# Token product of two batches by seven block products, with the sums of the token matrices made in the attention

## The chip, the core and the metric

One core of a Trainium2 chip runs the whole program in one launch. The metric is the device time in microseconds. TensorE (PE) multiplies, VectorE (DVE), ScalarE (ACT) and GpSimd (POOL) work on tiles in SBUF; VectorE and ScalarE also on PSUM, where TensorE puts its results. SyncE (SP) issues all the DMAs.

## The reference

Three blocks follow each other on 2 batches of 768 tokens with 512 channels.

```python
# attention, 8 heads of 64; banded mask with 8 global and 96 local positions
x = softmax(q @ k.T / 8 + bias, masked) @ v            # [2, 768, 512]
# block 1
theta = x @ w_theta                                    # 512 x 512
zr, zi = x * cos(theta), x * sin(theta)
y = einsum('ts,bsd->btd', w_tok_r, zr) + einsum('ts,bsd->btd', w_tok_i, zi)   # 768 x 768 each
u = x + y
v = u + relu(u @ w_ch)                                 # 512 x 512
# block 2
h = relu(v @ w_in)                                     # 512 x 1024
out = (h * sigmoid(conv3_over_tokens(h, conv_w))) @ w_out
```

## The kernel before

Each engine has a written-out queue of its own and works through it strictly in order; semaphores join the queues. A matrix of float32 is split into a high and a low part of type fp32r, and a product is three matmuls: high x high, high x low, low x high. So every operand of the large products needs a copy (the high part) and a subtraction (the low part).

Stages, in TensorE's order:

- *Attention.* 48 units of a pair of heads and 128 query rows. VectorE takes maxima, ScalarE exponentials and copies of transposed rows, TensorE the products. SP loads q and k of a pair (`load_qk`) and v (`load_v`), each when the pair before has been used. GpSimd has the splits of w_theta and of the first two row blocks of the token matrices (`split_rows`), once the biases are ready.
- *Theta product*, 12 tiles t of 128 tokens: `x_tile` (transpose), `high_x` on ScalarE, `low_x` on VectorE, `theta` on TensorE (12 matmuls of 512 columns), `turns` on ScalarE, `angles` on VectorE, `clamp` on GpSimd, `trigs` on ScalarE (absolute value, two sines), `weigh` on VectorE (times x), `high_z` on ScalarE, `low_z` on GpSimd. `TRIG_AT` says behind which theta tiles the six z blocks of batch 0 are made; those of batch 1 are made beside the token product.
- *Token product*, 12 tiles s (6 of each batch): `mix_tokens(s)` is 6 blocks x 2 (real, imaginary) x 3 = 36 matmuls of 512 columns. Row block s of the two token matrices is loaded (`load_w_tok`, 768 KB), split by `high_rows` on ScalarE and `low_rows` on VectorE, and `add_y` adds the result to x. Both batches load and split the same rows.
- From tile 6 on, the channel product is woven in: `transpose_u(c)`, `high_u`, `low_u`, `mix_channels(c, j)`, `add_mix`, `high_v`, `low_v`, for c of four half batches and j of four channel blocks. w_ch is loaded after the last theta tile; ScalarE makes its high and GpSimd its low half.
- `hidden(n)` (12 matmuls of 386 columns), the convolution and the gate, then `output`; the last 24 hidden products alternate with output products.

Lines: theta, channel and hidden products all run at the helper's L452; scores L470, transposed rows L483, weighted v L498, x transposes L509; the token product is L591, u transposes L605, output L649. `clamp` is L373, `low_z` L378, w_ch's low half L389, `low_v` L401, w_out's low half L408; `trigs` L772 to L776; `high_z` L782; `angles` L1030 and L1033, `weigh` L1129, `low_rows` L1135, `add_y` L1140, `low_u` L1159; SP's `load_qk` L226, `load_v` L237, `load_w_tok` L244.

Of the kernel before, what the change touches and what calls it, by code (L numbers as in the profile page):

```python
# [30 lines left out]
def build(nc, q, k, v, qk_laid, v_laid, counts, w_theta, w_tok, w_ch, w_in, conv_w, w_out, out):  # L31
# [21 lines left out]
    with ctx:  # L53
# [18 lines left out]
        wT = [at("wT0", [P, 2, 2 * NT, P], F32R, 41), at("wT1", [P, 2, 2 * NT, P], F32R, 53)]  # L72
        wrows = at("wrows", [P, 2, 2 * NT, P], F32, 65)
# [3 lines left out]
        def att(name, shape, dt):  # L77
# [23 lines left out]
        assert a0 <= 173, a0  # L101
# [23 lines left out]
        z = [at("z0", [P, NT, 2, 2, C], F32R, 125), at("z1", [P, NT, 2, 2, C], F32R, 77)]  # L125
# [8 lines left out]
        vT = [at("vT0", [P, 2, CB, S], F32R, 125), at("vT1", [P, 2, CB, S], F32R, 77)]  # L134
        winraw = at("winraw", [P, 2, F], F32, 149)
        uT = at("uT", [P, 2, CB, HALF], F32R, 157)
        vtmp = at("vtmp", [P, 2, HALF], F32, 169)
        win = at("win", [P, 2, CB, F], F32R, 173)
# [4 lines left out]
        h_sb = at("h_sb", [P, 2, 2, HC + 2], F32, 101)  # L143
        gf = at("gf", [P, 2, HALF], F32, 113.25)
        ob = at("ob", [P, 3, C], F32, 117)
# [10 lines left out]
            r_step r_ready trig_ready trig_step zf_ready z_hi z_lo wrows_in0 wrows_in1 w_early w_hi w_lo y_ready  # L156
# [9 lines left out]
            theta_read, k_ready, r_step, r_ready, trig_ready, trig_step, zf_ready, z_hi, z_lo, wrows_in0,  # L166
            wrows_in1, w_early, w_hi, w_lo, y_ready, u_ready, winraw_in0, winraw_in1, win_high, win_ready, ut_ready,
# [4 lines left out]
        qk_in, v_in, wrows_in = [qk_in0, qk_in1, qk_in2], [v_in0, v_in1], [wrows_in0, wrows_in1]  # L172
# [10 lines left out]
        Y_BANK = [bank[6], bank[7]]  # L183
# [5 lines left out]
        def u_bank(c):  # L189
            return [bank[0], bank[1], bank[4], bank[5]] if c < 3 else [bank[0], bank[1], bank[0], bank[1]]  # L190
# [28 lines left out]
        def _(sp):  # L219
# [63 lines left out]
            for s in range(4, 9):  # L283
                load_w_tok(s)
# [30 lines left out]
        def _(pool):  # L315
# [69 lines left out]
            for n in range(NT, TT):  # L385
                low_z(n)
# [893 lines left out]
```

## Time and profile before

| | us |
|---|---|
| median of 3 runs (lowest, highest) | 412.71 (412.51, 413.0) |
| the profiled execution, whole | 412.85 |
| its span in the profile | 411.1 |
| TensorE busy | 404.7 |
| VectorE, ScalarE, GpSimd busy | 214.4, 215.9, 129.9 |
| token product, 432 matmuls, sum of single durations | 99.3 |

Single durations of matmuls overlap each other, so the length of a piece in the chain divided by its count is the pace of a matmul; the mean duration of one is longer. Spans on GpSimd are rough. The granted clock stands at full speed in every slice of the page.

### The profile page before, as it was taken

What the parts mean: (1) busy time and instruction counts of PE and PEld (TensorE: products, weight loads), DVE (VectorE), ACT (ScalarE), POOL (GpSimd) and SP (SyncE); (2) the same over time, 40 slices, a digit from 0 to 9 for tenths busy, and PEclk for the clock granted to TensorE, in tenths of its full rate; (3) what the DMA queues carried; (4) which work ended last, traced back from release to release, by engine and by line L of the source; (5) the groups of instructions that cost most, each with busy time, mean ns of one, the idle gap of its engine ahead of it and who ended that gap; (6) DMA issues with size and microseconds to landing.
All of it is one profiled execution on the core that took longest, in us unless ns stands there. A gap on an engine that the chain in (4) does not pass through costs nothing.

```text
span 411.1 us, 6208 instructions
## 1 busy us (share of the span) xinstructions
PE 404.7 (98%) x2268; PEld 349.0 (85%) x2268; DVE 214.4 (52%) x577; ACT 215.9 (53%) x414; POOL 129.9 (32%) x106
## 2 busy tenths in 40 slices
PE   7999999999999999999999999999999999999996
PEld 3888888888788788888898888999999898999985
DVE  5866666665788734537453251477543443434320
ACT  3766666674778546564342320378563635544431
POOL 2293000000266722248412410147653221212120
PEclk9999999999999999999999999999999999999999
DMA  7954442340000322333530000202100200010022
GB/s 253 416 217 158 159 143 93 82 153 4 0 1 2 102 78 77 85 141 125 186 129 1 2 0 0 104 0 53 51 2 0 78 1 1 16 63 2 0 77 77
DMA packets 12271, 32.17 MB, mean 78 GB/s; under 512 B 4176, under 2 KB 4432, under 8 KB 12240
## 3 DMA queue, kind: packets, MB, share of 16 engines
q1 hardware_dynamic: 12240, 31.77, 22.6%
q8 instruction: 18, 0.29, 0.3%
q14 instruction: 13, 0.11, 0.1%
HBM read 28.62 MB, written 3.15 MB: 77 GB/s over the span
## 4 chain that ended last, share of the span: by engine, by line
PE 95%; DVE 2%; issue 2%; ACT 1%; ACTq 0%
PE bank L452 30%; PE bank L591 24%; PE bank L649 16%; PE bank L498 9%; PE bank L470 6%; PE bank L483 6%; PE bank L605 1%; PE bank L562 1%; PE bank L509 1%; DVE xT L1022 0%; ACT trig L776 0%; DVE bank L1030 0%; DVE trig L1129 0%; ACT xT L725 0%; ACT trig L772 0%
## 5 line engine op out<-in xcount | busy, mean ns | idle before, releaser
L591 PE MATMUL bank<-z,wT 128*128 128x512 f32 x432 | 99.3, 390 | 0.0
L591 PEld LDWEIGHTS bank<-z,wT 128*128 128x128 f32 x432 | 80.8, 188 | 16.6
L452 PE MATMUL bank<-vT,win 128*128 128x386 f32 x384 | 73.3, 340 | 0.0
L452 PEld LDWEIGHTS bank<-vT,win 128*128 128x128 f32 x384 | 68.4, 188 | 1.8
L649 PE MATMUL bank<-wout,g 128*128 128x512 f32 x288 | 69.6, 390 | 0.0
L649 PEld LDWEIGHTS bank<-wout,g 128*128 128x128 f32 x288 | 53.9, 188 | 9.7
L1206 DVE SCALAR_TENSOR_TENSOR bank<-h_sb,convw,bank 128x384 f32<-128x384 f32 x32 | 19.9, 623 | 66.7 <-ACT bank L865 66.7
L859 ACT ACTIVATE h_sb<-bank 128x386 f32<-128x386 f32 x32 | 15.8, 494 | 74.0 <-PE bank L452 72.9
L414 POOL TENSOR_TENSOR g<-gf,g 128x384 fp32r<-128x384 f32 x32 | 32.5, 1017 | 68.0 <-ACT g L879 68.0
L498 PE MATMUL bank<-v_sb,pT 128*128 128x65 f32 x352 | 44.6, 268 | 0.0
L498 PEld LDWEIGHTS bank<-v_sb,pT 128*128 128x128 f32 x352 | 43.1, 192 | 0.0
L719 ACT ACTIVATE pT<-bank 128x512 f32<-128x512 f32 (+1 forms) x48 | 27.0, 562 | 25.9 <-PE bank L483 25.9
L708 ACT ACTIVATE pr<-biased,small 128x232 f32<-128x232 f32 (+1 forms) x96 | 39.6, 463 | 1.3 <-DVE small L992 1.3
L378 POOL TENSOR_TENSOR z<-trig,z 128x1024 fp32r<-128x1024 f32 x12 | 29.4, 2452 | 30.8 <-ACT z L782 30.8
L452 PE MATMUL bank<-wth,xT 128*128 128x512 f32 x144 | 36.2, 400 | 0.9 <-DVE xT L1022 0.8
L401 POOL TENSOR_TENSOR vT<-vtmp,vT 128x384 fp32r<-128x384 f32 x16 | 16.3, 1018 | 64.4 <-ACT vT L818 64.2
L763 ACT ACTIVATE wT<-wrows 128x1536 fp32r<-128x1536 f32 x10 | 14.9, 1489 | 41.2 <-PE bank L591 41.2
L1140 DVE TENSOR_TENSOR x<-bank,x 128x512 f32<-128x512 f32 x12 | 8.3, 692 | 53.4 <-PE bank L591 53.4
L373 POOL TENSOR_SCALAR th_r<-th_r 128x512 f32<-128x512 f32 x12 | 9.4, 781 | 83.7 <-DVE th_r L1033 83.7
L452 PE MATMUL bank<-uT,wch 128*128 128x384 f32 x192 | 35.4, 335 | 0.0
L452 PEld LDWEIGHTS bank<-uT,wch 128*128 128x128 f32 x192 | 33.7, 188 | 0.4
L992 DVE CUSTOM_DVE_ANT_0 biased<-bank,bias 128x232 f32<-128x232 f32 (+1 forms) x96 | 32.6, 378 | 1.2 <-PE bank L470 0.9
(77 smaller groups left out, 501.8 us busy)
## 6 DMA issues: line engine op xcount, KB each, us to landing
wrows<-w_tok_laid SPq DMA_DIRECT2D x12, 768.0 KB, 4.4
v_sb<-v_laid SPq DMA_DIRECT2D x8, 780.0 KB, 4.6
qk_sb<-qk_laid SPq DMA_DIRECT2D x7, 792.0 KB, 4.3
out<-ob SPq DMA_DIRECT2D x12, 256.0 KB, 2.2
winraw<-w_in_in SPq DMA_DIRECT2D x4, 512.0 KB, 3.8
woutraw<-w_out_in SPq DMA_DIRECT2D x8, 256.0 KB, 2.7
wthraw<-w_theta_in SPq DMA_DIRECT2D x1, 1024.0 KB, 12.1
wchraw<-w_ch_in SPq DMA_DIRECT2D x1, 1024.0 KB, 5.1
```

Of the source, the lines that this page charges most:

```text
L378: pool.tensor_tensor(z[b][:, i, 1], trig[:, n % 2], z[b][:, i, 0].bitcast(F32), ALU.subtract)\
L414: pool.tensor_tensor(g[c % 2][:, 1, f, :], gf[:, n % 2, :], g[c % 2][:, 0, f, :].bitcast(F32), ALU.subtract).then_inc(g_lo, 1)
L452: last = pe.matmul(dst, w[a], m[b], start=(i == 0 and j == 0), stop=(i == n - 1 and j == 2))
L470: last = pe.matmul(S_BANK[u % 2][:, h, cols], qk_sb[rows, p % 3, i * P:(i + 1) * P], qk_sb[rows, p % 3, S + c0:S + c1], start=True, stop=True)
L483: last = pe.transpose(PT_BANK[u % 2][:, slot * P:(slot + 1) * P], pr[:, u % 2, h, cols], ident[:])
L498: last = pe.matmul(O_BANK[u % 2][:, h * OW:(h + 1) * OW], pT[:, u % 2, slot * P:(slot + 1) * P], v_sb[:, pp, i, chunk, h, :], start=(chunk ...
L591: last = pe.matmul(Y_BANK[s % 2][:], wT[s % 2][:, hi, ri * NT + blk, :], z[b][:, blk, lo, ri, :], start=(blk == 0 and ri == 0 and j == 0), ...
L649: last = pe.matmul(OUT_BANK[t % 4][:], g[c % 2][:, hi, f, i * P:(i + 1) * P], wout[:, lo, f, :], start=(f == 0 and j == 0), stop=(f == FB ...
L708: last = act.activation(pr[:, u % 2, h, cols], biased[:, u % 2, h, cols], ACT.Exp, bias=small[:, u % 2, 2 + h:3 + h], scale=-1.0)
L719: act.activation(d, src, ACT.Copy).then_inc(pt_copied, 1)
L992: dve.tensor_tensor_reduce(biased[:, u % 2, h, cols], S_BANK[u % 2][:, h, cols], bias[:, h0 + h, :] if i else bias0[:, h0 + h, :], -SCALE, ...
L1206: dve.scalar_tensor_tensor(out=c, in0=h[:, 1:HALF + 1], scalar=convw[:, 1, f:f + 1], in1=c, op0=ALU.mult, op1=ALU.add).then_inc(conv_step, 1)
```

## The change

The two token matrices and the two batches are taken as one 2 x 2 block product. A has the rows of tokens 0 to 383 and 384 to 767, and the real and imaginary matrix side by side: A11 = w_r0, A12 = w_i0, A21 = w_r1, A22 = w_i1. B has B11, B12 = zr of batch 0 and 1, and B21, B22 = zi of batch 0 and 1. Strassen's scheme makes the four blocks of the result from seven products (k = 0 to 6) instead of eight. Each has 3 tiles (`NI`) of 18 matmuls. A result tile is added to or subtracted from one or two tiles of x.

- *Sums of A.* GpSimd's `prepare(i)`, three times in the attention, replaces `split_rows`. The operands of k = 0 and 1 stay in SBUF (`a_ops`, 6 slots); those of k = 2 to 6 go through two `stage` buffers to a DRAM tensor `a_kept` (15 parts of 768 KB), written by SP between the loads of the attention, and are read back into slots 0 to 3 from tile 6 on. w_theta is split between the second and the third `prepare`. The row loads and splits beside the token product (`load_w_tok`, `high_rows`, `low_rows`) are gone.
- *Sums of B.* VectorE makes `own_difference` (zi - zr of batch 0), `other_difference` (zr - zi of batch 1) and `sums`. ScalarE and VectorE convert B for k = 2 to 6 (`high_b`, `low_b`), in the two sides of `b_ops` by turns. `high_z` and `low_z` are left for batch 0 alone; the first waits until all sums of A are made and stored, since its tile lies over the raw rows and the stage.
- `add_y` has one or two additions a tile, 36 in all for 12 before.
- The order of the half batches in the channel product is 1, 2, 0, 3 (`MIXED`); win, winraw, vT, uT, h_sb and ob have other places, the last channel products and transposes stand elsewhere among the hidden products.

```diff
+        ADDS = (((1, ALU.add), (3, ALU.subtract)), ((1, ALU.add), (0, ALU.add)), ((2, ALU.add), (0, ALU.subtract)),
+                ((2, ALU.add), (3, ALU.add)), ((0, ALU.add), (3, ALU.add)), ((0, ALU.add),), ((3, ALU.add),))
+        B_RAW = (zi[1], zd, zr[0], zi[0], zr[1])
+        MIXED = (1, 2, 0, 3)
...
@@ SP
+            def load_w_raw(i):
+                if i >= 2:
+                    sp.wait_ge(staged, 5 * (i - 1))
+                for half in range(2):
+                    sp.dma_start(w_raw[:, i % 2, half]..., w_tok[i + NI * half]...).then_inc(w_raw_in[i % 2], 16)
+            def store_a(m):
+                i, part = divmod(m, 5)
+                sp.wait_ge(staged, m + 1)
+                sp.dma_start(a_kept[NI * part + i], stage[:, m % 2].bitcast(F32)).then_inc(stored_a[m % 2], 16)
             def banded():
-                for p in range(2, NP):
+                kept = 0
+                for p, count in zip(range(2, NP), (0, 3, 2, 3, 2, 5)):
                     if p + 1 < NP:
                         load_qk(p + 1)
                     load_v(p)
+                    for m in range(kept, kept + count):
+                        store_a(m)
+                        if m == 4:
+                            load_w_raw(2)
+                    kept += count
...
+            def load_a(n):
+                if n == 0:
+                    for m in range(2):
+                        sp.wait_ge(stored_a[m], 16 * ((NK + 1 - m) // 2))
+                sp.wait_ge(y_ready, n + 1 if n < 4 else n + 3)
+                sp.dma_start(a_ops[:, n % 4]..., a_kept[n]).then_inc(a_in[n % 4], 16)
@@ GpSimd
+            def prepare(i):
+                (w_r0, w_i0), (w_r1, w_i1) = ([w_raw[:, i % 2, half, ri] for ri in range(2)] for half in range(2))
+                pool.wait_ge(w_raw_in[i % 2], 32 * (i // 2 + 1))
+                steps = 13 * i
+                def step(ins):
+                    nonlocal steps
+                    ins.then_inc(prep_step, 1)
+                    steps += 1
+                    pool.wait_ge(prep_step, steps)
+                def whole(dst, a):
+                    step(pool.tensor_copy(dst[0], a))
+                    return pool.tensor_tensor(dst[1], a, dst[0].bitcast(F32), ALU.subtract)
+                def summed(dst, a, b, op):
+                    step(pool.tensor_tensor(w_sum[:], a, b, op))
+                    return whole(dst, w_sum[:])
+                def kept(part):
+                    m = 5 * i + part
+                    if m >= 2:
+                        pool.wait_ge(stored_a[m % 2], 16 * (m // 2))
+                    if part:
+                        pool.wait_ge(staged, m)
+                    return [stage[:, m % 2, half] for half in range(2)]
...
+                step(summed(resident(i), w_r1, w_i1, ALU.add))
+                whole(resident(NI + i), w_i1)
+                summed(kept(0), w_r0, w_i0, ALU.add).then_inc(staged, 1)
+                whole(kept(1), w_r0).then_inc(staged, 1)
+                summed(kept(2), w_r0, w_i1, ALU.add).then_inc(staged, 1)
+                summed(kept(3), w_i0, w_i1, ALU.subtract).then_inc(staged, 1)
+                summed(kept(4), w_r1, w_r0, ALU.subtract).then_inc(staged, 1)
             def banded():
                 pool.wait_ge(bias_ready, H)
+                prepare(0)
+                prepare(1)
                 split_w_theta()
-                for s in range(2):
-                    split_rows(s)
+                prepare(2)
@@ TensorE
             def mix_tokens(s):
+                k, i = divmod(s, NI)
+                side, slot = b_side(k), a_slot(s)
...
+                if k >= 2:
+                    n = s - 2 * NI
+                    pe.wait_ge(a_in[n % 4], 16 * (n // 4 + 1))
+                    pe.wait_ge(u_ready, n + 1 if n < 2 else s - 1)
+                for blk in range(NT):
+                    if k == 0 and i == 0:
+                        pe.wait_ge(z_lo, blk + 1)
+                    if k >= 2 and i == 0 and blk % 2 == 0:
+                        pe.wait_ge(b_lo, NI * (k - 2) + blk // 2 + 1)
+                    for j, (hi, lo) in enumerate(((0, 0), (0, 1), (1, 0))):
+                        last = pe.matmul(y_bank(s)[:], a_ops[:, slot, hi, blk, :], b_ops[:, side, blk, lo, :], ...)
@@ TensorE, order
-            for s in range(NT):
+            for s in range(2 * NI + 1):
                 mix_tokens(s)
             transpose_u(0)
-            mix_tokens(6)
+            mix_tokens(7)
             mix_channels(0, 0)
             mix_channels(0, 1)
-            mix_tokens(7)
+            mix_tokens(8)
             mix_channels(0, 2)
             mix_channels(0, 3)
+            for s in range(9, 13):
+                mix_tokens(s)
...
@@ ScalarE
             def high_z(n):
-                act.wait_ge(zf_ready, n + 1)
-                act.activation(z[b][:, i, 0], trig[:, n % 2], ACT.Copy).then_inc(z_hi, 1)
+                act.wait_ge(d_ready, n + 1)
+                if n == 0:
+                    act.wait_ge(staged, NK)
+                    for m in range(2):
+                        act.wait_ge(stored_a[m], 16 * ((NK + 1 - m) // 2))
+                act.activation(b_ops[:, :, n, 0, :], zraw[:, 0:2, n, :], ACT.Copy).then_inc(z_hi, 1)
@@ VectorE
             def angles(t):
                 dve.wait_ge(k_ready, t + 1)
+                if t == 4:
+                    dve.wait_ge(staged, NK)
...
+            def own_difference(i):
+                dve.wait_ge(zf_ready, i + 1)
+                dve.tensor_tensor(z_diff[:, i, :], zi[0][:, i, :], zr[0][:, i, :], ALU.subtract).then_inc(d_ready, 1)
+            def sums(two):
+                blks = slice(2 * two, 2 * two + 2)
+                for dst, a in ((zr[1], zr[0]), (zr[0], zi[1]), (zi[0], zi[1])):
+                    dve.tensor_tensor(dst[:, blks, :], a[:, blks, :], dst[:, blks, :], ALU.add).then_inc(t_ready, 1)
+            for blk in range(NT):
+                weigh(NT + blk)
+                other_difference(blk)
+                if blk >= NI:
+                    add_y(blk - NI)
+            dve.wait_ge(t_ready, NT)
+            for two in range(NI):
+                low_b(2, two)
+                add_y(NI + two)
+                sums(two)
+            for two in range(NI):
+                low_b(3, two)
+            add_y(6)
             low_u(0)
```

## Rows read from the trace of the kernel before

**Rows 1.** The page: busy time (span, instructions) and the chain that ended last.
```profile
PE 404.7 (98%) x2268; PEld 349.0 (85%) x2268; DVE 214.4 (52%) x577; ACT 215.9 (53%) x414; POOL 129.9 (32%) x106
...
PE 95%; DVE 2%; issue 2%; ACT 1%; ACTq 0%
```

**Rows 2.** The chain that ended last in time: start us, length us, engine, result, line.
```profile
1.54 3.59 PE bank L562 x8
...
98.33 3.01 PE bank L452 x12
...
111.99 3.04 PE bank L452 x12
...
137.35 48.96 PE bank L591 x216
...
276.43 16.83 PE bank L452 x96
```

**Rows 3.** GpSimd in order of time: start us, duration us, line, operation, tiles, idle before.
```profile
18.00 1.89 POOL L339 CAST wth<-wthraw 128x2048 fp32r<-128x2048 f32 x1 [14.58 <-DVE bias L970]
19.98 4.53 POOL L341 TENSOR_TENSOR wth<-wthraw,wth 128x2048 fp32r<-128x2048 f32 x1
24.46 1.46 POOL L345 CAST wT<-wrows 128x1536 fp32r<-128x1536 f32 x1
...
103.51 0.62 POOL L373 TENSOR_SCALAR th_r<-th_r 128x512 f32<-128x512 f32 x1 [69.14 <-DVE th_r L1033]
...
140.10 2.40 POOL L378 TENSOR_TENSOR z<-trig,z 128x1024 fp32r<-128x1024 f32 x1
...
187.17 4.63 POOL L389 TENSOR_TENSOR wch<-wchraw,wch 128x2048 fp32r<-128x2048 f32 x1
```

**Rows 4.** Stretches: PE, PEld, DVE, ACT, POOL busy (instructions), clock, DMA share, GB/s.
```profile
18.00:34.00 16.00, 16.00 (x128) 12.94 (x128) 10.94 (x63) 11.08 (x27) 15.75 (x6) 1.00 0.62 226
34.00:60.00 26.00, 26.00 (x210) 21.60 (x210) 16.76 (x96) 17.95 (x43) 0.37 (x1) 1.00 0.44 148
...
112.00:137.00 25.00, 24.91 (x120) 20.24 (x121) 21.15 (x28) 19.25 (x33) 17.44 (x14) 1.00 0.00 1
...
293.00:390.00 97.00, 97.00 (x488) 88.47 (x487) 39.54 (x70) 48.26 (x102) 30.20 (x29) 1.00 0.06 20
```

**Rows 5.** GpSimd's groups by form: busy us, mean ns of one.
```profile
L408 POOL TENSOR_TENSOR wout<-woutraw,wout 128x512 fp32r<-128x512 f32 x8 | 10.3, 1291 | 0.0
```

**Rows 6.** The tile `wrows` (768 KB a load): from issue to landing.
```profile
DMA to landing us min/median/max: 4.2/4.4/15.4
```

**Rows 7.** SP's issues in order of time.
```profile
5.87 1.41 SPq L244 DMA_DIRECT2D wrows<-w_tok_laid  x2
...
31.84 0.33 SPq L237 DMA_DIRECT2D v_sb<-v_laid  x1
...
65.70 11.61 SPq L237 DMA_DIRECT2D v_sb<-v_laid  x2
```

**Rows 8.** ScalarE in order of time, the first operation of `trigs(0)`.
```profile
105.56 0.63 ACT L772 ACTIVATE trig<-th_r 128x512 f32<-128x512 f32 x1
```

**Rows 9.** VectorE in order of time.
```profile
108.78 1.23 DVE L1129 TENSOR_TENSOR trig<-trig,x 128x1024 f32<-128x1024 f32 x1 [1.54 <-ACT trig L776]
109.92 0.69 DVE L1030 SCALAR_TENSOR_TENSOR bank<-th_k,bank 128x512 f32<-128x512 int32 x1
...
140.62 2.96 DVE L1129 TENSOR_TENSOR trig<-trig,x 128x1024 f32<-128x1024 f32 x1 [1.19 <-ACT trig L776]
...
187.88 5.54 DVE L1135 TENSOR_TENSOR wT<-wrows,wT 128x1536 fp32r<-128x1536 f32 x1 [0.83 <-ACT wT L763]
193.34 1.94 DVE L1159 TENSOR_TENSOR uT<-bank,uT 128x384 fp32r<-128x384 f32 x4
...
197.40 1.76 DVE L1135 TENSOR_TENSOR wT<-wrows,wT 128x1536 fp32r<-128x1536 f32 x1 [0.83 <-ACT wT L763]
```

More of the change, by code:

```diff
@@ L28, with build @@
 PI_BELOW = 3.1415925
-def build(nc, q, k, v, qk_laid, v_laid, counts, w_theta, w_tok, w_ch, w_in, conv_w, w_out, out):
+def build(nc, q, k, v, qk_laid, v_laid, counts, w_theta, w_tok, w_ch, w_in, conv_w, w_out, a_kept, out):
     B, H, S, D = q.shape
@@ L263, in general @@
                                              .rearrange("(t p) d -> p t d", p=P)).then_inc(g_in, 16)
+                for m in range(NK):
+                    store_a(m)
+                    if m == 4:
+                        load_w_raw(2)
             load_first_qk()
@@ L363, in general @@
                 pool.iota(gcnt[:, 1, :], pattern=[[1, S]], base=0, channel_multiplier=0).then_inc(g_counts, 1)
+                prepare(0)
+                prepare(1)
                 split_w_theta()
-                for s in range(2):
-                    split_rows(s)
+                prepare(2)
             choose(pool, banded, general)
@@ new lines, in mix_tokens @@
+                for blk in range(NT):
[4 more added lines that the diff above has]
+                    for j, (hi, lo) in enumerate(((0, 0), (0, 1), (1, 0))):
+                        last = pe.matmul(y_bank(s)[:], a_ops[:, slot, hi, blk, :], b_ops[:, side, blk, lo, :],
+                                         start=(blk == 0 and j == 0), stop=(blk == NT - 1 and j == 2))
@@ L631, in hidden @@
                 cols = slice(0, HC) if half == 0 else slice(S - HC, S)
-                product(H_BANK[n % 2][:, 0:HC], [([win[:, part, blk, f * P:(f + 1) * P] for part in range(2)],
+                product(H_BANK[n % 2][:, 0:HC], [([win[blk][:, part, f * P:(f + 1) * P] for part in range(2)],
                                                   [vT[b][:, part, blk, cols] for part in range(2)])
@@ L1148, in _ @@
                     weigh(TRIG_AT[t])
-            for m in range(NT):
-                if m >= 1:
-                    add_y(m - 1)
-                    low_rows(m + 1)
-                weigh(NT + m)
+                    own_difference(TRIG_AT[t])
+            for blk in range(NT):
[3 more added lines that the diff above has]
+                    add_y(blk - NI)
             def low_u(c, blks=range(CB)):
```

387 lines of the change are left out of this document (196 added, 191 removed).

## The prediction

> **What bounds the kernel now.** I read the busy table first: TensorE works in 98% of the span, every other engine at most 53%, and the chain that ended last is 95% TensorE [rows 1]. So a matmul taken away pays at once, as long as nothing else comes late. The chain in time gives the places: attention to 98.3, theta product to 137.35, token product from there, its first six tiles in one piece of 48.96 us [rows 2]. I then read GpSimd in time: it works from 18.0 on splits, and the operation at 103.51 is the first after 69 us of waiting [rows 3], while in the theta stage VectorE is busy 21.15 of 25 us [rows 4]. Those two are where the change puts its work.
>
> **What goes.** The token product shrinks from 432 to 7 x 3 x 6 x 3 = 378 matmuls of 512 columns. 216 of them take 48.96 us in one piece [rows 2], 0.2267 each: 54 fewer are **-12.3 us** (a tile of 18 is 4.08). The row splits on ScalarE (10 `high_rows`) and VectorE (10 `low_rows`) go too; 15 conversions of B on each take their place.
>
> **GpSimd, the large added term.** Each of three `prepare(i)` issues, counted from the diff, 5 sums, 7 copies and 7 subtractions of 128x768: 12 two-input operations and 7 one-input ones. A two-input operation takes 1.29 us at 512 and 2.40 at 1024 elements, so about 1.85 at 768; a cast takes 1.46 at 1536 and 1.89 at 2048, so about 0.82 at 768; a dependent step starts 0.09 after the end of its releaser (19.98 less 18.00 less 1.89) [rows 3, 5]. With 17 such waits one prepare is 12 x 1.85 + 7 x 0.82 + 17 x 0.09 = 29.4 us, three are 88.3, and w_theta's split adds 6.5 (1.89 + 0.09 + 4.53) [rows 3]. The only form that no row shows is the sum into plain float32. Its bounds are a cast's 0.82 and a subtraction's 1.85; it has two inputs, so I take 1.85; 15 of them at 0.82 would save 15.5 us.
>
> GpSimd's start moves from 18.0 to about 21.7: the first raw rows stand in the queue where the first two old loads stood (issued at 5.9 to 6.6), and the slowest of those landed after 15.4 us [rows 6, 7]. Two `stage` slots go to memory by SP, whose queue holds each store behind a `load_v`. Store 0 waits for nothing but its data (34.0, `load_v(3)` passed at 31.84 [rows 7]); a landing of 768 KB took 4.2 to 15.4 us, 4.4 in the median [rows 6], which I take. So slot 0 is awaited 1.6 us, and the same happens once in every prepare (after each two parts of 4.8 and 2.8 us): 4.9 in all. GpSimd ends at 21.7 + 88.3 + 6.5 + 4.9 = **121.4**. w_theta's split is done at about 90, before 98.33, and costs nothing.
>
> SP's other queue: `load_v(6)` stands behind store 7 (about 74.4) where it went at 65.7 [rows 7]; it lands near 80, two us after pair 6 wants it. Attention may end 2 us later, but that time is swallowed by what follows.
>
> **What waits for GpSimd at 121.4.** `clamp(0)` is queued behind `prepare(2)`. ScalarE's `trigs(0)` waits for it, and behind `trigs(0)` stand `turns(2)` and `high_x(4)`; VectorE's `weigh(0)` stands before `angles(2)`. TensorE can do theta(0) to (3), then has nothing. Before, `trigs(0)` began at 105.56 [rows 8]; now at 121.4 + 0.6 = 122.0. VectorE has one more operation (`own_difference`, 0.6) ahead of `angles(2)`. So theta(4), at 111.99 [rows 2], comes at about 129.0: **+17.0**. The last store lands at 125.8, before `high_z(0)` at 127, and `angles(4)` comes later than 121.4, so these two new waits cost nothing more; with a landing over 5.6 us they would.
>
> The remaining theta tiles run at TensorE's pace with VectorE at 21.15 of 25 us [rows 4]; five more differences of 0.6 make 24.2, with queues in which a tile's slack is small. Bounds 0 and 3: I take **+1.0**. TensorE has also stood for some 13 us before theta(4). In this trace the first eight 512-column matmuls after the start took 3.59 us, 0.449 each, against 0.253 in a theta tile (3.04 for 12) [rows 2], though the granted clock reads 1.00 there: about the pace of the 1.2 GHz level. Ten such matmuls are **+2.0** (bounds 0 and 4.5). The Trainium skill, "TensorE: Matmul & The Clock Gate" (Part 1: The HAM clock gate), says that an idle window takes the array back to 1.2 GHz. By that rule every later standstill of the kind would pay again; it is a rival below.
>
> The token product starts at 137.35 + 20.0 = 157.35.
>
>
> **The token product.** Offsets from its start, M. `high_z(5)` now waits for a difference, and `low_z(5)`, before ending at 142.50 [rows 3], M+5.15, ends at M+5.75; block 5 was wanted at 3.4 in a tile that is now half as long. Tile 0 ends at 6.4: **+2.4**. Tiles 1 to 5 run on to 26.9.
>
> Tile 6 is the first whose B (side 1) must be converted anew, and this is VectorE's chain. A 1024-wide operation goes from start to start in 1.14 (108.78 to 109.92), a 512-wide one takes 0.69, some 0.6 in a row [rows 9]. From M+5.75 (`weigh(6)` behind `low_z(5)`, as the 2.96 us one at 140.62 was held to 143.58 by GpSimd's operation until 142.50 [rows 3, 9]): six weigh and difference pairs 10.5, `add_y` 0 to 4 with two additions each 6.2, `low_b` three 3.4, `sums(0)` and `sums(1)` 6.9: M+32.7. In it falls w_ch's low half on GpSimd, 4.63 us: before, VectorE's two-SBUF-input operation beside it took 5.54 instead of 1.76 [rows 3, 9]. All sums are of that kind; I add 4.2 (bounds 0 and 4.6): M+36.9. The Trainium skill, "SBUF — State Buffer" (Who interferes with whom), puts it as a lock: a VectorE operation with two SBUF inputs and a GpSimd one that reads SBUF shut each other out whole, and whichever comes first holds. By that rule the term could also be 0, if VectorE's run of sums holds the port; the rows show GpSimd as the holder in both cases.
> In attention I cost GpSimd's new company at nothing: while it was busy 15.75 of 16 us, VectorE's 63 operations took 0.174 us each, and 96 took 0.175 in the 26 us after, when it was idle [rows 4].
>
> TensorE wants blocks 4 and 5 of tile 6 at 29.6, so tile 6 ends at 38.3 instead of 31.0: **+7.3**. `transpose_u(0)` and tile 7 follow to 43.7. `mix_channels(0,0)` wants `low_u(0)`, and that stands behind `add_y(5)`, `sums(2)`, three `low_b(3)`, `add_y(6)`: 36.9 + 1.2 + 3.4 + 3.4 + 1.2 + 1.9 (four at 0.49 [rows 9]) = 48.0. **+4.4**. From here VectorE owes 5 us of additions and conversions per 8 us pair of tiles and TensorE leads again: `low_b(4)` to `low_b(6)` are done 8 us before their tiles, loads of 768 KB land in about 4.4 us and are issued three tiles ahead, w_in's four blocks end at M+121.6 on GpSimd against `hidden(0)` at M+129.6. Those cost nothing.
>
> In `hidden(0)` to `(8)` the second transposes and `mix_channels(3,0)` now follow their VectorE steps within 2.8 us rather than behind other products, and ScalarE, with some 2.1 us of work per step (48.26 busy in 97 us, a step of hidden and output taking 4.2 there [rows 4]) and w_out's conversion on top, meets five products of 2.1 in a row (eight in 16.83 [rows 2]): **+2.5**, bounds 0 and 6. After that the kernel is as before.
>
> **Sum.** Span 411.1 - 12.3 + 17.0 + 1.0 + 2.0 + 2.4 + 7.3 + 4.4 + 2.5 = **435.4 us**. The profiled execution took 412.85 with that span, 1.75 around it: 437.15; it lay 0.14 over the median: **437.0**.
>
> **Rivals.**
> 1. *Other side: the saved matmuls stand alone.* Its point is GpSimd's end: free by 103.5, it lets `clamp(0)` be on time; and VectorE must hide its additions as well. Then 412.7 - 12.3 = 400.4; with the waits of the token stage still there, 417. For it: GpSimd waited 69 us there [rows 3]. Against: 94.8 us of counted work begin at 21.7. It would need operations a fifth cheaper than their rows and VectorE's chain hidden as well. The limit for "faster" is a total of stalls under 12 us. Chance 0.04.
> 2. *Cheap sums.* The 15 sums cost what a cast does: GpSimd ends at 105.9, TensorE never stands long: 437.0 - 15.5 - 2.0 = 419.5. For it: no row shows the form. Against: every two-input row has one price per element. 0.07.
> 3. *VectorE's chain hides.* `low_b(2)` and `low_u(0)` do not come late, because GpSimd takes the port in gaps and the longer theta stage lets VectorE run ahead: 437.0 - 11.7 = 425.3. Against: `weigh` needs `trigs(6)`, behind the last theta tile. 0.09.
> 4. *Half speed again.* TensorE stands two or three times within tile 6 and before `mix_channels(0,0)`, for 3 to 5 us each. If it goes back to 0.449 us per matmul after each, as at the start [rows 2], that is 2 us each: 443. For it: the row of the start; against: nothing in this trace stands that long later. (It is the same rule of "TensorE: Matmul & The Clock Gate".) 0.10.
> 5. *Stores land late.* A write of 768 KB to memory beside loads, at twice 4.4 us, holds GpSimd three times 4.4 longer and the last store gates `high_z(0)`: 437 + 16 = 453. For it: `wrows` once took 15.4 under full queues [rows 6]; against: after 30 us the queues are mostly empty. 0.05.
> 6. The forecast, with its terms off by a few us each: 430 to 443. 0.65.
>
> **Numbers.** The likeliest is the forecast, 437.0. The range takes in rivals 3 and 4 and part of 2: 420 to 447. A difference of 0.2%, 0.8 us, is about what a measurement of this kernel can tell from none. Only rival 1 is faster, and not all of it: 0.04; same 0.01; slower 0.95.
>
> **What would show it.** 378 token matmuls near 0.227 us; 36 two-input and 21 one-input GpSimd operations of 768, at 1.85 and 0.82; `clamp(0)` near 121; TensorE idle from about 113 to 129, then slow matmuls; waits on `b_ops` in tile 6 and on `uT` before the first channel product; a VectorE sum held some 4 us beside w_ch's split. The forecast is wrong if GpSimd's sums are cheap, if `clamp(0)` comes before 110, or if VectorE is idle while tile 6 waits.

## The result: 440.03 us, and the profile after

| | us |
|---|---|
| changed kernel, median of 4 runs (lowest, highest) | 440.03 (439.04, 442.04) |
| kernel before on the same chip, median of 4 | 412.61 (412.5, 413.0) |
| ratio, with 95% interval | 1.0669 (1.0627 to 1.0711) |
| predicted | 437.0 (420 to 447), slower 0.95 |
| profiled execution, whole; its span | 440.78; 438.8 (before 411.1) |

The time lies 3 us above the forecast, inside the range. Its largest term is right in size and wrong in cause; most of what follows is about that.

From the page of the changed kernel: busy time, the clock in 40 slices, and the chain that ended last. They answer to [rows 1].

```profile
PE 415.0 (95%) x2214; PEld 355.0 (81%) x2214; DVE 253.1 (58%) x627; ACT 212.7 (48%) x413; POOL 190.2 (43%) x153
...
PEclk9999999655799998997999999999999999999999
...
PE 78%; DVE 12%; issue 6%; ACT 3%; ACTq 0%
```

TensorE is busy 10.3 us longer though it has 54 matmuls fewer. Read that against the clock: three slices of 11 us, from 77 to 110 us, stand at 6, 5 and 5 tenths, where the page before had full speed everywhere. Work at half clock counts as busy, so the busy table alone hides it.

TensorE of the changed kernel in order of time (start us, length us, operation, idle before); it answers to [rows 2]:

```profile
77.00 0.66 PE L555 MATMUL bank<-ident,pr 128*128 128x128 f32 x4
80.60 1.04 PE L570 MATMUL bank<-v_sb,pT 128*128 128x65 f32 x4 [2.94 <-issue]
...
83.55 1.81 PE L570 MATMUL bank<-v_sb,pT 128*128 128x65 f32 x8
...
116.71 2.97 PE L524 MATMUL bank<-wth,xT 128*128 128x512 f32 x12 [0.18 <-DVE xT L1097]
...
131.05 3.04 PE L524 MATMUL bank<-wth,xT 128*128 128x512 f32 x12 [1.33 <-DVE xT L1097]
...
150.24 3.02 PE L524 MATMUL bank<-wth,xT 128*128 128x512 f32 x12 [2.44 <-DVE xT L1097]
...
159.62 3.56 PE L664 MATMUL bank<-b_ops,a_ops 128*128 128x512 f32 x15
165.65 24.35 PE L664 MATMUL bank<-b_ops,a_ops 128*128 128x512 f32 x99 [2.46 <-POOL b_ops L456]
191.65 1.67 PE L664 MATMUL bank<-b_ops,a_ops 128*128 128x512 f32 x6 [1.65 <-DVE b_ops L1228]
...
197.38 2.93 PE L664 MATMUL bank<-b_ops,a_ops 128*128 128x512 f32 x6 [4.07 <-DVE b_ops L1228]
...
208.54 4.40 PE L524 MATMUL bank<-uT,wch 128*128 128x384 f32 x24 [1.21 <-DVE uT L1259]
```

From these the account by stages, beside [rows 2]:

| from | to | before | after | difference |
|---|---|---|---|---|
| start | theta(0) | 98.33 | 116.71 | +18.4 |
| theta(0) | theta(4) | 13.66 | 14.34 | +0.7 |
| theta(4) | token product (M) | 25.36 | 28.57 | +3.2 |
| M | end of the span | 273.75 | 279.2 | +5.4 |

They sum to the 27.7 us between the spans. Two thirds lie in the attention, where the forecast had "2 us later, but swallowed". Stretches of the changed kernel (PE, PEld, DVE, ACT, POOL busy with instructions, clock, DMA share, GB/s):

```profile
60.00:78.00 18.00, 17.66 (x140) 14.36 (x140) 11.87 (x68) 11.74 (x29) 16.57 (x12) 1.00 0.68 260
81.00:90.00 9.00, 9.00 (x40) 7.28 (x41) 3.45 (x18) 2.70 (x6) 8.86 (x5) 0.50 0.55 199
100.00:112.00 12.00, 12.00 (x56) 10.15 (x53) 4.23 (x22) 4.64 (x10) 10.98 (x8) 0.50 0.49 198
116.00:118.00 2.00, 1.82 (x11) 1.51 (x11) 1.29 (x5) 0.38 (x1) 0.99 (x1) 1.00 0.12 49
...
166.00:172.00 6.00, 6.00 (x21) 4.75 (x20) 5.90 (x7) 5.04 (x9) 0.00 (x0) 0.72 0.38 131
```

Up to 78 us the granted clock is 1.00 (2.4 GHz). After the 2.94 us in which TensorE stood it is 0.50 (1.2 GHz), and it stays there for over 30 us with TensorE busy 9.00 of 9 and 12.00 of 12 us. Eight products with v take 1.81 us there; they take 1.00 at full clock.

What TensorE stood for is on SP's queue (start us, length us, issues):

```profile
63.88 8.26 SPq L276 DMA_DIRECT2D a_kept<-stage  x3
72.18 0.43 SPq L253 DMA_DIRECT2D qk_sb<-qk_laid  x1
72.66 0.91 SPq L264 DMA_DIRECT2D v_sb<-v_laid  x1
```

Three stores come one after another, the last held until GpSimd has made its part; only then may `load_qk(7)` and `load_v(6)` (L264) go, 7 us later than at 65.70 in [rows 7]. v lands near 80.5.

GpSimd in order of time, which answers to [rows 3]:

```profile
22.18 1.81 POOL L402 TENSOR_TENSOR w_sum<-w_raw 128x768 f32<-128x768 f32 x1 [18.76 <-DMA w_raw<-w_tok_laid]
24.06 0.82 POOL L398 CAST a_ops<-w_sum 128x768 fp32r<-128x768 f32 x1
24.96 1.82 POOL L399 TENSOR_TENSOR a_ops<-w_sum,a_ops 128x768 fp32r<-128x768 f32 x1
...
115.17 1.82 POOL L399 TENSOR_TENSOR stage<-w_sum,stage 128x768 fp32r<-128x768 f32 x1
121.86 0.61 POOL L452 TENSOR_SCALAR th_r<-th_r 128x512 f32<-128x512 f32 x1 [4.86 <-DVE th_r L1110]
...
144.42 3.29 POOL L456 TENSOR_TENSOR b_ops<-zraw,b_ops 128x1024 fp32r<-128x1024 f32 x1
...
183.32 4.92 POOL L465 TENSOR_TENSOR wch<-wchraw,wch 128x2048 fp32r<-128x2048 f32 x1 [17.72 <-ACT wch L886]
```

Every price is as predicted (1.81 for 1.85, 0.82 for 0.82, the sum no cheaper than the subtraction); the end is 117.0 for 121.4, earlier mostly by shorter waits for `stage` slots. Read the bracket of `clamp(0)` (L452): `clamp(0)` did *not* wait for GpSimd's queue, as the forecast had it. GpSimd had been free for 4.86 us and waited for VectorE, because the slow attention had moved theta(0) to 116.71. So this trace does not show the predicted wait at all. The last two rows are taken up with VectorE's, further down.

### The profile page after: what moved, and what is told of

It is laid out like the page before. It is cut to its first block, busy times and chain, and to the rows that moved or that the text cites. A ratio compares the mean times of both kernels' runs of the same rounds, so it can differ in the third digit from the quotient of the medians.

```text
span 438.8 us, 6260 instructions
## 1 busy us (share of the span) xinstructions
PE 415.0 (95%) x2214; PEld 355.0 (81%) x2214; DVE 253.1 (58%) x627; ACT 212.7 (48%) x413; POOL 190.2 (43%) x153
## 4 chain that ended last, share of the span: by engine, by line
PE 78%; DVE 12%; issue 6%; ACT 3%; ACTq 0%
PE bank L524 25%; PE bank L721 15%; PE bank L664 12%; PE bank L570 10%; PE bank L555 7%; PE bank L542 7%; DVE zraw L1209 3%; DVE zraw L1223 2%; DVE x L1238 2%; DVE b_ops L1228 1%; PE bank L634 1%; PE bank L677 1%; ACT trig L846 1%; DVE uT L1259 1%; DVE xT L1097 1%
## 5 line engine op out<-in xcount | busy, mean ns | idle before, releaser
L664 PE MATMUL bank<-b_ops,a_ops 128*128 128x512 f32 x378 | 92.0, 402 | 8.2 <-DVE b_ops L1228 5.7
L664 PEld LDWEIGHTS bank<-b_ops,a_ops 128*128 128x128 f32 x378 | 72.7, 194 | 24.5 <-DVE b_ops L1228 6.6
L570 PE MATMUL bank<-v_sb,pT 128*128 128x65 f32 x352 | 52.4, 298 | 2.9 <-issue 2.9
L570 PEld LDWEIGHTS bank<-v_sb,pT 128*128 128x128 f32 x352 | 51.3, 223 | 3.1 <-issue 3.1
L1238 DVE TENSOR_TENSOR x<-x,bank 128x512 f32<-128x512 f32 x36 | 23.3, 682 | 26.6 <-PE bank L664 26.6
L402 POOL TENSOR_TENSOR w_sum<-w_raw 128x768 f32<-128x768 f32 x15 | 27.2, 1814 | 21.6 <-DMA w_raw<-w_tok_laid 18.8
L524 PEld LDWEIGHTS bank<-wth,xT 128*128 128x128 f32 x144 | 26.1, 188 | 10.8 <-DVE xT L1097 5.3
L542 PE MATMUL bank<-qk_sb 64*128 64x232 f32 (+1 forms) x192 | 33.9, 435 | 0.3 <-DVE small L1067 0.3
```

Source lines behind the costliest of these rows:

```text
L402: step(pool.tensor_tensor(w_sum[:], a, b, op))
L524: last = pe.matmul(dst, w[a], m[b], start=(i == 0 and j == 0), stop=(i == n - 1 and j == 2))
L542: last = pe.matmul(S_BANK[u % 2][:, h, cols], qk_sb[rows, p % 3, i * P:(i + 1) * P], qk_sb[rows, p % 3, S + c0:S + c1], start=True, stop=True)
L570: last = pe.matmul(O_BANK[u % 2][:, h * OW:(h + 1) * OW], pT[:, u % 2, slot * P:(slot + 1) * P], v_sb[:, pp, i, chunk, h, :], start=(chunk ...
L664: last = pe.matmul(y_bank(s)[:], a_ops[:, slot, hi, blk, :], b_ops[:, side, blk, lo, :], start=(blk == 0 and j == 0), stop=(blk == NT - 1 ...
L1238: last = dve.tensor_tensor(xt, xt, y_bank(s)[:], op)
```

## The experiments

Two theories compete for the 17 to 18 us ahead of the token stage. *Clock*: the late v makes TensorE stand, and the half clock behind it is the whole loss. *GpSimd*: its end near 117 is the loss, whatever the attention does. Both may hold, one over the other.

**e1: v ahead of the store.** SP's store counts between the loads, nothing else:

```diff
-                for p, count in zip(range(2, NP), (0, 3, 2, 3, 2, 5)):
+                for p, count in zip(range(2, NP), (0, 3, 2, 2, 3, 5)):
```

> The changed kernel, only SP's order altered: load_qk(7) and load_v(6) go ahead of store 7 instead of behind it (counts 0, 3, 2, 2, 3, 5). Theory: the late v made TensorE stand 2.9 us at 77.7, its clock fell to half, and the second half of the attention ran at half pace (attention ends at 116.7 instead of 98.3). With v in time the granted clock stays at 1.00, the theta product starts near 98.5, and GpSimd's end (117.0) becomes the limit as I had predicted: trigs(0) at 117.6, theta(4) at about 124.7 instead of 131.05, and a second fall of the clock while TensorE stands before theta(4): 440.0 - 6.4 + 0 to 2.5 = 433.5 to 436. Rival A: GpSimd's end is no limit, all of the loss in front of the token product was the clock: 440.0 - 18.4 = 421.5. Rival B: the clock fell for another reason than the stall (the longer work on other engines, the stores): it falls again and the time stays at 439 to 440.

Measured 439.44 (438.07 to 440.73), ratio 1.065 (1.0618 to 1.0682): no gain. TensorE's rows, then GpSimd's:

```profile
98.52 3.00 PE L524 MATMUL bank<-wth,xT 128*128 128x512 f32 x12 [0.18 <-DVE xT L1097]
...
126.70 5.01 PE L524 MATMUL bank<-wth,xT 128*128 128x512 f32 x12 [15.12 <-DVE xT L1097]
131.90 2.99 PE L524 MATMUL bank<-wth,xT 128*128 128x512 f32 x12
...
147.53 4.60 PE L524 MATMUL bank<-wth,xT 128*128 128x512 f32 x12 [2.44 <-DVE xT L1097]
```
```profile
117.13 1.80 POOL L399 TENSOR_TENSOR stage<-w_sum,stage 128x768 fp32r<-128x768 f32 x1
118.90 1.19 POOL L452 TENSOR_SCALAR th_r<-th_r 128x512 f32<-128x512 f32 x2
```

The attention is repaired (98.52), and now the predicted picture stands there: `clamp(0)` right behind GpSimd's last subtraction (118.90), TensorE standing 15.12 us before theta(4), and twelve matmuls in 5.01 instead of 2.99, the +2.0 for the restart that I had forecast. The two limits lie over each other; taking the first away shows the second at almost the same height. The expected gain of a few us did not come: GpSimd ended 1.9 us later than in the changed kernel, and theta(9), after a wait of the same 2.44, ran slowly here (4.60) and not there (3.02). The time alone would fit rival B (439 to 440); the rows rule it out, since the attention runs at full pace to its end.

**e3: the stall alone, in the kernel before.**

```diff
-                    sp.wait_ge(o_ready, NT * (p - 1))
+                    sp.wait_ge(o_ready, NT * (p if p == 6 else p - 1))
```

> The kernel before, one wait altered: load_v(6) waits for unit 35 instead of unit 29 to be done, so that v of pair 6 is issued at 77.0 instead of 65.7 and lands some 3 us after pair 6 wants it. Nothing of the change is in it. Theory: TensorE stands about 3 us at 78, and the clock then stays at half to the end of the attention, as in the changed kernel: 412.7 + 3 + 15 = 431 (428 to 433). Rival: the stall costs what it lasts: 416 (415 to 417), and the granted clock stays at 1.00.

Measured 427.25 (427.1 to 427.4), ratio 1.0356 (1.0335 to 1.0377): +14.6 us for a stand of 3.52, just under the expected 428 to 433. TensorE, then stretches:

```profile
81.62 1.09 PE L498 MATMUL bank<-v_sb,pT 128*128 128x65 f32 x4 [3.52 <-issue]
...
112.89 2.99 PE L452 MATMUL bank<-wth,xT 128*128 128x512 f32 x12 [0.18 <-DVE xT L1022]
```
```profile
82.00:90.00 8.00, 8.00 (x36) 6.58 (x35) 2.69 (x14) 2.70 (x6) 0.00 (x0) 0.50 0.84 221
90.00:104.00 14.00, 14.00 (x63) 11.37 (x62) 5.63 (x31) 4.95 (x12) 0.00 (x0) 0.50 0.01 4
```

Nothing of the change is in this kernel: GpSimd is idle (0.00) and from 90 us the DMAs are quiet (4 GB/s), yet the clock is 0.50. So GpSimd's work did not bring it down, and traffic does not hold it there. The loads were still running while TensorE stood, so this run alone leaves them as a rival; e4 takes it up.

**e4: TensorE works while it waits for v.** In the changed kernel, with v as late as it is:

```diff
+                if u >= 2:
+                    pe.wait_ge(x_done, u - 1)
+                if u == 6 * NT:
+                    for _ in range(14):
+                        pe.matmul(O_BANK[u % 2], idle[:, 0:P], idle[:], start=True, stop=True)
                 if i == 0:
                     pe.wait_ge(v_in[pp], 16 * (p // 2 + 1))
-                if u >= 2:
-                    pe.wait_ge(x_done, u - 1)
```

> The changed kernel with 14 idle matmuls of 512 columns (about 3 us) on TensorE just ahead of its wait for v of pair 6; v comes as late as before. Theory (a stall lets the clock fall): the clock stays at 1.00, the attention ends at about 101, GpSimd's end at 117 is the limit: as the run with v in time, 433.5 to 436. Rival (the late v costs by itself, or the clock falls for another reason): 439 to 441.

The wait for `x_done` only moves ahead, because the filling matmuls write the same bank. Measured 438.35 (438.26, 438.44), ratio 1.0625 (1.0604 to 1.0646). TensorE, then a stretch:

```profile
78.38 2.97 PE L566 MATMUL bank<-idle 128*128 128x512 bf16 x13
82.25 0.66 PE L573 MATMUL bank<-v_sb,pT 128*128 128x65 f32 x4 [0.90 <-DMA v_sb<-v_laid]
...
102.70 2.99 PE L524 MATMUL bank<-wth,xT 128*128 128x512 f32 x12 [0.18 <-DVE xT L1100]
...
125.83 4.90 PE L524 MATMUL bank<-wth,xT 128*128 128x512 f32 x12 [10.09 <-DVE xT L1100]
```
```profile
98.00:112.00 14.00, 13.82 (x88) 12.04 (x87) 7.73 (x20) 5.17 (x11) 12.64 (x10) 1.00 0.43 170
```

With v as late as before (here 82.25, there 80.60) but the wait filled, the granted clock stays at 1.00 and the attention ends at 102.70, 14 us before the changed kernel's. From 78 to 82 us the DMAs move 374 GB/s here as there, so the traffic is not what lets the clock fall: it is the standing, not the lateness of v. The time is nearly the same again (above the expected 433.5 to 436), because theta(4) still waits 10.09 for GpSimd; it comes 5.2 us sooner than in the changed kernel, and two slow tiles (4.90 at theta(4), 4.60 at theta(9), for 3.0) take most of that back.

Behind the rows, the rule: the Trainium skill, "TensorE: Matmul & The Clock Gate" (Part 1: The HAM clock gate), says that an idle TensorE is put back to 1.2 GHz; this trace agrees (0.50 behind 2.94 and 3.52 us). It also has the clock come back with sustained work; in the attention's small products it did not for over 20 us of unbroken busy time, where the 512-column products of the theta stage had it back within one tile (5.01, then 2.99 in e1).

**e5: GpSimd shorter, on top of e1.** The stored parts of the second and third `prepare` use the first 384 of 768 columns; the other half of those parts is left out.

```diff
+                n = SB // 2 if i else SB
-                summed(kept(0), w_r0, w_i0, ALU.add).then_inc(staged, 1)
+                summed(kept(0), w_r0, w_i0, ALU.add, n).then_inc(staged, 1)
...
```

> As the run with v ahead of store 7, and in the second and third prepare the five stored parts are made for the first 384 of 768 columns only; the rest of these parts is left out (the loads, stores and products keep their sizes). GpSimd's end moves from 119 to about 101.6 us. Theory (GpSimd's end was a limit of its own, hidden behind the slow attention): clamp(0) and trigs(0) are on time, TensorE does not stand 15.1 us before theta(4) and does not restart at half pace (5.01 instead of 3.0 us): 439.4 - 13.9 - 2.0 = 423.5 (422 to 426). Rival (once TensorE no longer stands there, VectorE and ScalarE, which used that time, make it wait as long later in the theta stage): 432 or more.

Measured 426.86 (424.73 to 429.95), ratio 1.0367 (1.032 to 1.0415): 12.6 us under e1 and just above the expected 422 to 426. TensorE:

```profile
113.96 3.02 PE L525 MATMUL bank<-wth,xT 128*128 128x512 f32 x12 [2.57 <-DVE xT L1098]
```

With GpSimd done at 106 instead of 119, theta(4) comes at 113.96 instead of 126.70. Only now, with both limits taken down, does the time fall. The GpSimd term of the forecast is shown, at 12.7 us for 13 us of GpSimd.

**e2 and e6: VectorE's chain.** e2 moves `sums` out of the loop in front of tile 6; e6 is e2's order with e1's, and with `add_y` set between the later conversions:

```diff
             for two in range(NI):
                 low_b(2, two)
                 add_y(NI + two)
-                sums(two)
...
             add_y(7)
+            sums(0)
             add_mix(0)
             add_mix(1)
+            sums(1)
+            sums(2)
```

> The changed kernel, only VectorE's order altered: sums(0) to sums(2) (nine additions of 1.14 us) are no longer between low_b(2) and add_y, but behind low_u(0), around the first add_mix. Theory: tile 6 waited 1.65 and 4.07 us and the first channel product some 3 us for VectorE's chain, of which these sums are the largest part, together with w_ch's low half on GpSimd that holds one of them for 4.6 us. With the sums later tile 6 and the channel product start without a wait: 440.0 - 9 = 431 (430 to 433), and low_b(4) is still done before tile 12. Rival: VectorE has the same work to do, and the waits only move (to the channel product, to tile 8 or to tile 12): 437 to 440.

> As the run with v ahead of store 7, with the sums behind low_u(0) as in the run with the sums later, and the additions to x of tiles 9 to 11 and 15 to 17 in between the conversions low_b(4) and low_b(6) instead of behind them. Theory: the sums cost tile 6 and the first channel product 5.7 and 2.6 us; that run gave 4.0 of it back at tile 11, which waited for an addition queued behind low_b(4). With the additions in between nothing is given back: 439.4 - 8.3 = 431 (430 to 433). Rival (VectorE is simply full and every order pays): 435 to 439.

e2: 438.62 (437.38 to 441.2), ratio 1.0641 (1.0597 to 1.0686), a miss. TensorE shows where the gain went:

```profile
168.40 27.03 PE L664 MATMUL bank<-b_ops,a_ops 128*128 128x512 f32 x111 [2.87 <-POOL b_ops L456]
...
225.56 10.08 PE L664 MATMUL bank<-b_ops,a_ops 128*128 128x512 f32 x36 [3.99 <-DVE x L1238]
```

Tile 6 no longer waits (111 in one piece), but tile 11 waits 3.99 us for an addition queued behind three conversions, and then runs slowly (10.08 for 36, where 36 in front took 8.39); theta(9) also ran slowly here (4.58). e6 takes the wait at tile 11 away too and has 431.94 (429.09 to 433.89), ratio 1.0445 (1.039 to 1.0501), 7.5 under e1 and as expected. So this order is worth 7.5 us net. It is not true that nothing is given back: in the profiled run the first channel product comes 10.5 us sooner behind M than in e1 (M + 38.8 for M + 49.3), and 3.8 are lost again at 268, where a channel product waits 2.26 us for VectorE's `low_u` and then takes 10.07 for 48 matmuls instead of 8.51.

**e7, e8, e9, e11: can both limits be taken away in earnest?** On top of e6, e7 loads the raw rows first and gives ScalarE the high halves of w_theta and of the parts without a sum, so that GpSimd is done earlier:

```diff
+            load_w_raw(0)
             load_qk(2)
...
-            load_w_raw(0)
             load_w_raw(1)
...
+                low(kept(1), w_r0, (2, 8, 10)[i]).then_inc(staged, 1)
+                low(resident(NI + i), w_i1, (1, 7, 9)[i])
...
+            HIGHS = {8: (high_resident, 0), 9: (high_kept, 0), 11: (high_theta, 0), 12: (high_theta, 1), 13: (high_theta, 2),
+                     14: (high_theta, 3), 17: (high_resident, 1), 23: (high_kept, 1), 34: (high_resident, 2),
+                     39: (high_kept, 2)}
```

> The run before this one, and GpSimd earlier with nothing left out: the first raw rows are loaded ahead of q and k of pair 2 and of w_theta (start at 18.0 instead of 22.2), the parts of a prepare come in an order in which no stage slot is awaited, and ScalarE makes the high half of w_theta and of the six unsummed parts between the units of the attention. GpSimd ends at 18.0 + 86.5 = 104.5, just when clamp(0) is wanted (103.5 before). Theory: the attention keeps its length (ScalarE has 0.5 us to spare in a unit of 1.88), theta(4) comes at about 113: 431 - 14 - 2 = 415 (412 to 418). Rival: ScalarE's copies stretch the attention, or a copy waits for GpSimd and the clock falls again: 425 to 435.

Three of its four runs took 456.81, 457.1 and 457.48, one 425.32; so no ratio is drawn from it. The profiled run is the one with 456.81. ScalarE's row, then stretches:

```profile
57.25 0.84 ACT L825 ACTIVATE stage<-w_raw 128x768 fp32r<-128x768 f32 x1 [6.95 <-DMA a_kept<-stage]
```
```profile
52.00:56.00 4.00, 1.13 (x9) 0.69 (x8) 0.62 (x3) 0.00 (x0) 3.78 (x4) 1.00 1.01 392
60.00:100.00 40.00, 40.00 (x176) 32.70 (x175) 14.97 (x80) 15.96 (x37) 30.29 (x18) 0.50 0.49 171
```

In this run the attempt to mend the second limit made the first anew: one copy on ScalarE waited 6.95 us for a store, with the DMAs full (392 GB/s); TensorE stood 5.61 us behind it and then ran at 0.50 from 57 to 138 us, nearly to the end of the attention at 140.60. In the run with 425.32 the mean granted clock was 0.98 instead of 0.90 to 0.91, so it missed the long fall. It has no trace, and why is open.

e8 issues `load_w_raw(1)` behind the first store and leaves that copy to GpSimd:

```diff
+                        if m == 0:
+                            load_w_raw(1)
...
-                low(kept(1), w_r0, (2, 8, 10)[i]).then_inc(staged, 1)
+                if i == 1:
+                    whole(kept(1), w_r0).then_inc(staged, 1)
+                else:
+                    low(kept(1), w_r0, (2, 0, 9)[i]).then_inc(staged, 1)
```

> The run with GpSimd earlier, whose ScalarE stood 6.95 us in its queue for a stage slot and took the attention with it, mended: GpSimd makes the high half of that one part itself, and the second pair of raw rows is loaded only behind store 0, so that the first stores do not queue behind it. GpSimd's end by its operations: 106.5. Theory: no stall in the attention, so the clock stays at 1.00 there and the attention ends at 98.5; clamp(0) at 106.5 makes theta(4) come at 114 instead of 127.1, without a slow restart: 431.9 - 13 - 2 = 417 (414 to 420). Rival: ScalarE's eight copies lengthen the attention (it was 1.3 us longer per copy in the run before): 425 or more.

Measured 421.78 (421.21 to 422.4), ratio 1.0231 (1.0214 to 1.0248), above the expected 414 to 420: GpSimd ends at 109.9 instead of 106.5. TensorE:

```profile
117.69 4.35 PE L532 MATMUL bank<-wth,xT 128*128 128x512 f32 x12 [5.74 <-DVE xT L1131]
...
137.88 4.50 PE L532 MATMUL bank<-wth,xT 128*128 128x512 f32 x12 [2.44 <-DVE xT L1131]
...
154.56 27.06 PE L672 MATMUL bank<-b_ops,a_ops 128*128 128x512 f32 x111 [2.87 <-POOL b_ops L464]
```

Some 11 us of waits are left, and each of the two in the theta stage is paid again in slow matmuls. e9 moves `own_difference` behind the next tile's steps and the last transposed rows ahead of hidden(0):

```diff
+                if t - 1 in TRIG_AT and t <= 10:
+                    own_difference(TRIG_AT[t - 1])
...
-                    own_difference(TRIG_AT[t])
...
-            hidden(0)
             low_u(3, (0, 1))
+            hidden(0)
```

> The run e8 with two more orders: own_difference of a z block behind the next tile's angles and low_x on VectorE (it was held 2.76 us by GpSimd's low_z, and the tenth theta tile waited 2.44 us for it and then restarted slowly), and high_u and low_u of the last half batch ahead of the steps of hidden(0) and hidden(1) (waits of 0.92 and 0.60 us). Theory: 417 - 2.4 - 1.6 - 1.2 = 412 (409 to 415), about the kernel before. Rival: the waits of the theta stage move to the next block: 415 to 417.

Measured 421.09 (418.94 to 424.21), ratio 1.0213 (1.0154 to 1.0272): no difference from e8 that the spread lets one tell, and a miss of its 409 to 415. The waits moved (theta(9) from 2.44 to 0.80, theta(10) from none to 1.22, tile 0 from 2.87 to 4.23), their sum hardly; that is the rival's mechanism, at a time above its 415 to 417 as well. e11 sets `clamp(0)` ahead of GpSimd's last part, and the splits of z later in the theta stage:

```diff
+                if i == 2:
+                    clamp(0)
...
+    SPLIT_AT = {4: (0, 1), 7: (2, 3), 9: (4,), 11: (5,)}
```

> The run e8 with the orders around what still waits: clamp(0) on GpSimd ahead of the last part of the third prepare; high_z and low_z of blocks 0 and 1 at theta tile 4 and of blocks 2 and 3 at tile 7 (instead of one tile behind each weigh), so that no low_z of GpSimd stands against a weigh or difference of VectorE and none waits for the stores; low_z(5) ahead of clamp(11); high_u and low_u of the last half batch ahead of the steps of hidden(0) and hidden(1). Theory: the rest over the kernel before is three waits of the theta and token stage with the slow restart behind each (5.7 + 1.4 before theta(4), 2.4 + 1.5 before theta(9), 2.9 + 1.9 before block 5 of tile 0, of which 0.8 goes) and 1.5 in the hidden stage: 421.8 - 7.1 - 3.9 - 0.8 - 1.2 = 409 (407 to 412): the saved matmuls show at last. Rival (VectorE, at 5.4 us of 6 in the theta stage, makes the waits come back in other places, as in e9): 416 to 420.

Measured 417.05 (415.34 to 418.14), ratio 1.0101 (1.0083 to 1.0119), the best version, but in the rival's range and not in the theory's. TensorE:

```profile
115.82 3.04 PE L537 MATMUL bank<-wth,xT 128*128 128x512 f32 x12 [2.14 <-DVE xT L1136]
...
142.57 4.60 PE L537 MATMUL bank<-wth,xT 128*128 128x512 f32 x12 [2.09 <-DVE xT L1136]
...
151.29 25.69 PE L677 MATMUL bank<-b_ops,a_ops 128*128 128x512 f32 x111 [0.72 <-POOL b_ops L467]
```

Tile 0 and theta(4) wait less, but theta(11) waits 2.09 behind an `own_difference` of 2.77 us beside two `low_z`, and restarts slowly. The attention is longer too: theta(0) comes at 100.63, with ScalarE's copies in it, where e1 had 98.52. No version of the seven products that I ran beats the kernel before.

**e10: how short a stand does it?** In the kernel before, v of pair 6 a little later:

```diff
-                    sp.wait_ge(o_ready, NT * (p - 1))
+                    sp.wait_ge(o_ready, 34 if p == 6 else NT * (p - 1))
```

> The kernel before with load_v(6) waiting for unit 33 to be done instead of unit 29, so that v lands about 1.3 us after it is wanted (3.5 us in the run with the late v). Theory (the clock falls only after a stall of some length): TensorE stands 1 to 2 us and the clock stays at 1.00: 413.5 to 414.5. Rival (any stall in the attention lets it fall): 425 or more.

Measured 412.79 (412.23 to 413.35), ratio 1.0004 (0.9994 to 1.0015). The edit gave a stand of 0.22 us only, less than the 1 to 2 that were wanted, and the clock stayed at 1.00; so it tests neither the theory nor the rival. The 0.90 us that e4 stood behind its filling work did not lower the clock either. Where between these and 2.94 us the attention's clock begins to fall is left open.

## Why the prediction came out, and which step failed

**Right: the pace and the prices.** The 378 matmuls run at the old pace: 72 of them take 16.36 us, 0.227 each, so the -12.3 holds. GpSimd's start (22.18 for 21.7) and its two prices hold too. Rival 2 is out, since a sum costs 1.81 like any two-input operation. The waits for `stage` slots were 1.8 us in all instead of 4.9, since stores landed in 3.7 us in the median, which rules out rival 5 as well. TensorE's stand before theta(4) was put at some 13 us in one place and at 113 to 129 in another; e1, where it shows, has 15.12.

**The step that failed** is the sentence on `load_v(6)`: "Attention may end 2 us later, but that time is swallowed by what follows." The stand was sized nearly right (2.94), its price was not. It took away TensorE's clock where it does not come back soon: from the same product with v to theta(0), the changed kernel needs 36.11 us (80.60 to 116.71), e1 needs 20.36 (78.16 to 98.52). That is 2.9 us of standing and 15.7 of slow work. e3 shows the same without the change (3.5 + 10.9; there the clock came back sooner), and e4 with it: 20.45 us from v to theta(0) once the wait is filled. Rival 4 had the mechanism, and put it into the token stage at 2 us a time, where it came as well (0.50 from 198 to 202 us behind the wait of 4.07), but not into the attention.

**Right in size by luck.** The +17.0 before theta(4) was argued by GpSimd's end. In the changed kernel that end is hidden (theta(4) at 131.05, forecast 129.0, for the other reason); e1 and e5 show that it is real and nearly as large. The loss is the larger of the two, not their sum, so the total came out at 440 all the same. Had I predicted only the slow attention, I would have got the same number.

**Theta stage, +1.0 and +2.0 forecast, +3.9 measured** (0.7 and 3.2 of the account). The cold restart at theta(4) did not occur in the changed kernel, since TensorE stood only 1.33 us there. The differences cost more than their 0.6 us: VectorE of the changed kernel in order of time, beside the last two of GpSimd's rows above:

```profile
145.50 2.76 DVE L1214 TENSOR_TENSOR zraw<-zraw 128x512 f32<-128x512 f32 x1
...
182.55 7.91 DVE L1223 TENSOR_TENSOR zraw<-zraw 128x1024 f32<-128x1024 f32 x3
192.71 3.48 DVE L1223 TENSOR_TENSOR zraw<-zraw 128x1024 f32<-128x1024 f32 x3
```

`own_difference` took 2.76 us beside `low_z`, which took 3.29 (2.40 in [rows 3]), and theta(9) then waited 2.44. I had left this meeting out, though I had priced the one with w_ch's split: there three sums took 7.91 for 3.48, 4.4 us where the term said 4.2. Both agree with the Trainium skill, "SBUF — State Buffer" (Who interferes with whom): a VectorE operation with two SBUF inputs and a GpSimd operation that reads SBUF shut each other out. At `low_z` each was the longer for it, so GpSimd may not have been the only holder.

**Token stage, +2.4 +7.3 +4.4 +2.5 forecast.** Tile 0 waited 2.46. Tile 6 waited 1.65 + 4.07 = 5.7, but the tiles before it had lost 2 us at a lowered clock (0.72 from 166 to 172) behind tile 0's wait: they end at 190.0, M + 30.4, where 114 matmuls at 0.227 and the wait make M + 28.3. VectorE's chain set the end of both, so the first channel product came at M + 48.9 (forecast M + 48.0). The hidden stage waited 1.8 instead of 2.5. From M to the end the forecast was +4.3, measured +5.4. Rival 3 (the chain hides) is out: e6 shows 7.5 us of it. Of rival 1, e11 shows what is left when most waits are mended: 412.7 - 12.3 = 400.4 was its floor, 417 was reached, and the rest lies in an attention 2.3 us longer, in waits that the orders tried only moved, and in the slow matmuls behind them.

## What to carry to other kernels

Work put on an idle engine must be counted against the moment its queue is next wanted, and its stores against every load that stands behind them in the same DMA queue. A stand of the bounding engine is not worth its own length: 3 us in a stage of small matmuls cost 15 (e3) to 18. Where a change makes two things late at once, mend both before judging either: the attention's stand alone taken away (e1, e4) gave 2 us or less, with GpSimd's end as well (e5) 13 us. GpSimd's end alone was not tried; in the changed kernel GpSimd had been free for 4.86 us when `clamp(0)` came, so it would have given little (not shown).

## What the runs showed of the hardware

- At 0.50 granted clock the attention's products keep TensorE counted as busy 100% and the clock still does not rise, in the changed kernel from 81 us to about 114, in e3 from 82 to about 105, in e7 from 57 to 138. The length of the fall (33, 23 and 81 us) does not follow that of the stand (2.94, 3.52 and 5.61). What brings the clock back there is open.
- In the 512-column stages a stand of 2.1 to 2.4 us was followed by a slow tile in e1, e8 and at theta(11) of e11 (4.50 to 4.60 us for 12; granted clock 0.51 from 148 to 150 us in e1), and not in the changed kernel (3.02, clock 1.00) nor at theta(4) of e11 (3.04 behind 2.14). What decides between the two is open.
- Stores of 768 KB beside the attention's loads landed 3.7 us after their issue in the median (15 of them); the median was 4.9 to 5.2 in e8, e9 and e11, and 6.6 in e7, with the DMAs near 400 GB/s in many stretches before 60 us.
